# The second gate's logits taken from each weighed output tile of the first expert layer instead of from a pass over the stored activations

### What is the reference?

```python
N, D, E, F = 3072, 512, 8, 1024

def _moe_ref(x, w_gate, w_noise, noise, w1, w2):      # first layer: top 2 of 8
    ...
    for e in range(E):
        for k in range(2):
            mask = top2[:, k] == e
            h = np.maximum(x[mask] @ w1[e], 0.0)
            out[mask] += top2_w[mask, k, None] * (h @ w2[e])

def _moe2_ref(x, w_gate, w1, w2):                     # second layer: top 1 of 8
    logits = x @ w_gate
    expert_idx = np.argmax(logits, axis=1)
    logits_shift = logits - logits.max(-1, keepdims=True)
    probs = np.exp(logits_shift)
    probs /= probs.sum(-1, keepdims=True) + 1e-09
    gate_w = probs[np.arange(N), expert_idx]
    for e in range(E):
        mask = expert_idx == e
        h = np.maximum(x[mask] @ w1[e], 0.0)
        out[mask] = gate_w[mask, None] * (h @ w2[e])
```

### What was edited?

VectorE multiplies each weighed tile `y` by five of the gate's eight columns and sums along the row in one instruction each (`dots`, result in `accum_out`, the products themselves go to unused banks). GpSimd multiplies by the other three (`multiply`), and ScalarE sums these (`sums`). GpSimd then adds the 128 x 8 logits to `logits_d` in memory by the same row numbers as the tile (`add_logits`). The last two tiles take all eight columns on VectorE. ScalarE may not overwrite `y` before the dots and products of the tile before are done (`weigh`). The gate pass is gone: the logits are loaded once, in two transfers. The gate's columns are loaded broadcast to all partitions. GpSimd's loop scatters first and gathers after, and the products for nobody, the second layer's first steps and the low parts of its first four weight pieces stand in another order.

```diff
-GT = 4
-GROUPS = NT // GT
-UNITS = GROUPS * DC
+BY_DVE = 5
+BY_ACT = E - BY_DVE
...
-    def load(self, sp, u):
-
-        g, cc = divmod(u, DC)
-        if u >= self.AHEAD:
-            sp.wait_ge(self.sem("g_turned"), u - self.AHEAD + 1)
-        rows = self.x2_d[(g * GT + 1) * P:((g + 1) * GT + 1) * P, cc * P:(cc + 1) * P]
-        sp.dma_start(self.x_in[u % self.AHEAD][:, :, :], rows.rearrange("(i p) c -> p i c", p=P))\
-          .then_inc(self.sem(f"g_in{u % self.AHEAD}"), 16)
...
+    def load_logits(self, act, b):
+
+        lo, hi = AT2[b], AT2[b] + COUNT2[b]
+        rows = self.logits_d[(lo + 1) * P:(hi + 1) * P, :].rearrange("(t p) e -> p t e", p=P)
+        act.dma_start(self.lg[:, lo:hi, :], rows).then_inc(self.sem(f"g_lg{b}"), 16)
...
-    def product(self, pe, u):
...
-        out = self.ps_l[g % 2][0:2 * E, :]
-        pe.matmul(out, self.w_both[:, cc, :, :].rearrange("p a e -> p (a e)"), self.x_hi[u % 4][:, :],
-                  start=(cc == 0), stop=False)
-        pe.matmul(out, self.w_high[:, cc, :, :].rearrange("p a e -> p (a e)"), self.x_lo[u % 4][:, :],
-                  start=False, stop=(cc == DC - 1)).then_inc(self.sem("g_p"), 1)
...
+            sp.wait_ge(sem("place_done"), 3)
+            x.load_cols(sp, gate_rows)
             x.load_rest(sp)
 
-            sp.wait_ge(sem("x2_whole"), 1)
-            for u in range(UNITS):
-                g.load(sp, u)
...
             x.gather(pool, EARLY)
+            m = x.tiles_but_one(pool)
             x.scatter(pool, 0)
-            m = x.tiles(pool)
             pool.wait_ge(s("xt_done"), EARLY + 1)
             x.keep_gate(pool, EARLY)
             x.gather(pool, EARLY + 1)
+            x.multiply(pool, 0)
+            pool.wait_ge(s("xt_done"), EARLY + 2)
+            x.keep_gate(pool, EARLY + 1)
+            x.gather(pool, EARLY + 2)
+            x.add_logits(pool, 0)
             x.pool_loop(pool, 1, m)
-            pool.sem_inc(sem("x2_whole"), 1)
...
+            x.all_added(pool, m)
...
             pe.sem_inc(z.s("turned"), 2)
-            pe.wait_ge(sem("g_w"), 2)
-            g.keep_busy(pe, 10, 1)
-            for u in range(-3, UNITS - 4):
-                g.transposes(pe, u + 3)
-                if u < -1:
-                    g.keep_busy(pe, 1, 1)
-                if u >= 0:
-                    g.product(pe, u)
-                if u >= 2 and (u - 2) % DC == DC - 1:
-                    g.back(pe, (u - 2) // DC)
-            g.transposes(pe, UNITS - 1)
-            g.keep_busy(pe, 1, 1)
+            g.keep_busy(pe, 30, 0)
             g.ranks(pe, 0)
-            g.keep_busy(pe, 1, 1)
-            g.back(pe, 4)
-            g.product(pe, UNITS - 4)
-            g.keep_busy(pe, 3)
+            g.keep_busy(pe, 4)
             for i in range(3):
                 pe.wait_ge(sem("g_hot"), i + 1)
                 g.early_places(pe, i * 4, i * 4 + 4)
+                g.keep_busy(pe, 1)
             pe.wait_ge(sem("g_hot_pool"), 1)
             pe.wait_ge(sem("g_hot"), 4)
             g.early_places(pe, 12, 16).then_inc(sem("g_placed"), 1)
-            g.keep_busy(pe, 2)
-            g.product(pe, UNITS - 3)
-            g.product(pe, UNITS - 2)
-            g.product(pe, UNITS - 1)
-            g.keep_busy(pe, 1, cols=256)
-            g.back(pe, 5)
-            g.keep_busy(pe, 1)
+            g.keep_busy(pe, 6)
+            g.ranks(pe, 1)
+            g.keep_busy(pe, 3)
             pe.wait_ge(sem("g_place_read"), 1)
             z.x_transposes(pe, 0)
-            g.ranks(pe, 1)
+            g.keep_busy(pe, 2)
+            z.first_product(pe, 0)
+            z.x_transposes(pe, 1, second=True)
             pe.wait_ge(sem("g_hot"), 5)
             g.places(pe, 0, COUNT2[0])
-            z.first_product(pe, 0)
-            z.x_transposes(pe, 1, second=True)
             pe.wait_ge(sem("g_hot"), 6)
             g.places(pe, COUNT2[0], NT).then_inc(sem("g_placed"), 1)
-            g.keep_busy(pe, 4)
             z.first_product(pe, 1)
...
 
-            for u in range(UNITS - 2):
-                g.high(act, u)
-                if u >= 7 and (u - 7) % DC == 0:
-                    g.copy_lt(act, (u - 7) // DC)
-            g.exp(act, 0)
-            g.high(act, UNITS - 2)
-            g.high(act, UNITS - 1)
-            g.copy_lt(act, 4)
-            g.copy_lt(act, 5)
             for j in range(NSTAGE):
                 act.wait_ge(sem(f"stage_in{j}"), (E + 1) * (16 * NCHUNK // NSTAGE) + 16)
                 act.activation(weights[:, 2 * NCHUNK + j, :], stage[:, j, :], ACT.Copy).then_inc(sem("w_high"), 1)
+            act.wait_ge(s("logits_whole"), 1)
+            g.load_logits(act, 0)
+            g.load_logits(act, 1)
+            g.exp(act, 0)
+            g.exp(act, 1)
             z.high_x(act, 0)
-            g.exp(act, 1)
             z.high_x(act, 1)
             z.park(act, 0)
...
-            for u in range(UNITS - 4):
-                g.low(dve, u)
-                if u >= 8 and (u - 8) % DC == 0:
-                    g.copy_logits(dve, (u - 8) // DC)
-            g.copy_logits(dve, 3)
+            for j in range(NSTAGE):
+                early_low(j)
             g.choose(dve, step, 0)
-            g.low(dve, UNITS - 4)
             g.probs(dve, step, 0)
...
-            for u in range(UNITS - 3, UNITS):
-                g.low(dve, u)
-            g.copy_logits(dve, 4)
             step(dve.scalar_tensor_tensor(out=g.late[:, :], in0=g.total[:, 0:1], scalar=float(EARLY2 * P),
                                           in1=g.total[:, 0:1], op0=ALU.max, op1=ALU.subtract))
-            g.hot_places(dve, 0, 10)
-            g.copy_logits(dve, 5)
             g.choose(dve, step, 1)
-            g.hot_places(dve, 10, COUNT2[0]).then_inc(sem("g_hot"), 1)
+            g.hot_places(dve, 0, COUNT2[0]).then_inc(sem("g_hot"), 1)
+            g.probs(dve, step, 1)
+            g.slots(dve, step, 1)
             z.low_x(dve, 0)
-            g.slots(dve, step, 1)
             g.hot_rows(dve, COUNT2[0], NT)
             g.hot_places(dve, COUNT2[0], NT).then_inc(sem("g_hot"), 1)
-            g.probs(dve, step, 1)
...
+    def load_cols(self, sp, rows):
+
+        for to, frm in ((self.cols_wide, rows[0:E - 2, :]), (self.cols_rest, rows[E - 2:E, :])):
+            sp.dma_start(to[:, :, :], frm.unsqueeze(0).to_broadcast([P, *frm.shape]))\
+              .then_inc(self.sem("cols_in"), 16)
+
+    def multiply(self, pool, t):
+
+        s = self.s
+        pool.wait_ge(self.sem("cols_in"), 32)
+        pool.wait_ge(s("y_ready"), t + 2)
+        for i in range(BY_ACT):
+            pool.wait_ge(s("summed"), t * BY_ACT + (i + 1))
+            pool.tensor_tensor(self.prods[i % 2], self.y[:, 0:DM], self.cols[BY_DVE + i], ALU.mult)\
+                .then_inc(s("multiplied"), 1)
+
+    def sums(self, act, t, lo, hi):
+
+        s = self.s
+        act.wait_ge(s("logits_free"), t + 2)
+        for i in range(lo, hi):
+            at = BY_DVE + i
+            act.wait_ge(s("multiplied"), t * BY_ACT + (2 * BY_ACT + i + 1))
+            act.activation(self.prods[i % 2], self.prods[i % 2], ACT.Copy, accum_out=self.logits[:, at:at + 1])\
+               .then_inc(s("summed"), 1)
+
+    def dots_done(self, t, more=0):
+
+        return t * BY_DVE + (3 * BY_DVE + len(self.ps_unused) - 1 + more)
+
+    def dots(self, dve, t, n=BY_DVE, end=False, last=False, more=0):
+
+        s, y, logits = self.s, self.xg_b if end else self.y, self.logits_end if end else self.logits
+        dve.wait_ge(self.sem("cols_in"), 32)
+        dve.wait_ge(s("y_ready"), t + 2)
+        if not end:
+            dve.wait_ge(s("logits_free"), t + (1 if last else 2))
+        unused = self.ps_unused
+        at = BY_DVE + more + (BY_DVE if last else 0) if end or last else 0
+        for e in range(n):
+            dve.wait_ge(s("dotted"), t * BY_DVE + (2 * BY_DVE + more + e))
+            dve.scalar_tensor_tensor(out=unused[(at + e) % len(unused)][:, :], in0=y[:, 0:DM], scalar=1.0,
+                                     in1=self.cols[e], op0=ALU.mult, op1=ALU.mult,
+                                     accum_out=logits[:, e:e + 1]).then_inc(s("dotted"), 1)
+
+    def add_logits(self, pool, t, end=False, by_dve=False, more=0):
+
+        s, to_row, logits = self.s, self.to_row_end if end else self.to_row, self.logits_end if end else self.logits
+        if not (isinstance(t, int) and t == 0):
+            pool.wait_ge(s("logits_added"), t * 16)
+        if end:
+            pool.sem_inc(s("logits_free"), 1)
+        pool.wait_ge(s("dotted"), self.dots_done(t, more))
+        if not by_dve:
+            pool.wait_ge(s("summed"), t * BY_ACT + (BY_ACT + 2))
+        pool.nop(nofuse=True)
+        at = bass.IndirectOffsetOnAxis(ap=to_row[:, 0:1].bitcast(U32), axis=0)
+        pool.indirect_dma_start(self.logits_d, at, logits[:, :], None, bounds_check=NPAD - 1,
+                                oob_is_err=True, compute_op=ALU.add).then_inc(s("logits_added"), 16)
...
```

(134 more changed lines are left out.)

76 lines of the change are left out of this document (27 added, 49 removed).

### What does the profiler show before the change?

The page is one execution under the profiler, slowest core; times in us unless marked ns, Lnnn a source line. Parts: engine busy times, 40 slices in busy tenths (PEclk is TensorE's granted clock), DMA queues, the critical chain, the costliest instruction groups (busy, mean ns, idle before and its releaser), DMA issues. The chain is left out here.

```text
span 1137.5 us, 29741 instructions
## 1 busy us (share of the span) xinstructions
PE 1083.8 (95%) x7969; PEld 875.7 (77%) x7970; DVE 641.5 (56%) x1348; ACT 272.1 (24%) x528; POOL 333.5 (29%) x486
## 2 busy tenths in 40 slices
PE   5988888999999999999999999989999999999997
PEld 4767676888888888888888888856678888877786
DVE  2778696463553643634636446317886236666863
ACT  3556311121212121212121212115211221112112
POOL 2004443332232322323323323220133223333332
PEclk9999899999999999999999999999999999999999
DMA  8999937786775875866858666559287547777973
GB/s 318 327 382 357 324 118 202 208 246 182 213 213 139 218 207 145 246 174 179 235 151 228 198 154 197 139 132 241 83 263 233 183 137 214 239 233 233 292 230 109
DMA packets 126990, 242.33 MB, mean 213 GB/s; under 512 B 17454, under 2 KB 70878, under 8 KB 126960
## 3 DMA queue, kind: packets, MB, share of 16 engines
q1 hardware_dynamic: 48608, 108.84, 29.3%
q10 hardware_dynamic: 61728, 90.25, 24.7%
q0 software_dynamic: 16624, 42.88, 17.1%
HBM read 165.97 MB, written 76.73 MB: 213 GB/s over the span
## 5 line engine op out<-in xcount | busy, mean ns | idle before, releaser
L1632 PE MATMUL moe_ps_h<-weights,moe_x_hi 128*128 (+1 forms) x640 | 251.4, 393 | 4.0 <-DVE moe_h_turned L1741 2.1
L1632 PE MATMUL moe_ps_y<-weights,moe_h_hi 128*128 (+1 forms) x616 | 247.5, 402 | 6.3 <-issue 3.9
L1633 PE MATMUL moe_ps_h<-weights,moe_x_hi 128*128 (+1 forms) x640 | 249.6, 390 | 0.0
L1633 PE MATMUL moe_ps_y<-weights,moe_h_hi 128*128 (+1 forms) x616 | 240.4, 390 | 0.0
L1750 DVE SCALAR_TENSOR_TENSOR moe_h_lo<-moe_h_moved,moe_h_hi 128x256 fp32r<-128x256 f32 x308 | 110.3, 421 | 227.5 <-ACT moe_h_hi L1712 227.4
L1637 PE MATMUL moe_ps_h<-weights,moe_x_lo 128*128 (+1 forms) x640 | 171.5, 390 | 0.1
L1712 ACT ACTIVATE moe_h_hi<-moe_h_moved 128x1024 fp32r<-128x1024 f32 x77 | 81.7, 1062 | 365.1 <-PE moe_ps_y L1637 294.2
L150 DVE TENSOR_TENSOR weights<-stage,weights (+1 forms) x128 | 156.7, 1225 | 19.7 <-DVE weights L144 19.7
L1637 PE MATMUL moe_ps_y<-weights,moe_h_lo 128*128 (+1 forms) x616 | 152.1, 389 | 0.0
L1632 PEld LDWEIGHTS moe_ps_h<-weights,moe_x_hi 128*128 128x128 f32 x640 | 120.6, 188 | 34.7 <-issue 7.8
L1741 DVE STREAM_TRANSPOSE moe_h_turned<-moe_ps_h 128x512 f32<-128x512 f32 x160 | 107.5, 699 | 58.1 <-issue 33.4
(11 more groups left out here) (273 smaller groups left out, 887.9 us busy)
## 6 DMA issues: line engine op xcount, KB each, us to landing
stage<-in_w SPq DMA_DIRECT2D x128, 512.0 KB, 4.6
h_d<-moe_h_turned ACTq DMA_DIRECT2D x80, 512.0 KB, 3.1
moe_h_moved<-h_d ACTq DMA_DIRECT2D x320, 128.0 KB
v_sb<-in_v SPq DMA_DIRECT2D x24, 520.0 KB, 5.7
k_sb<-in_k SPq DMA_DIRECT2D x24, 368.0 KB, 5.7
x_d<-zero SPq DMA_DIRECT2D x27, 260.0 KB, 5.8
q_sb<-in_q SPq DMA_DIRECT2D x24, 256.0 KB, 4.5
x_d<-x_sb ACTq DMA_DIRECT2D x24, 256.0 KB, 5.6
```

The lines of the kernel that those rows point to most:

```text
L1632: pe.matmul(out, a_hi, b_hi, start=(i == 0), stop=False)
L1633: pe.matmul(out, a_hi, b_lo, start=False, stop=False)
```

### How long did it take before?

| | us |
|---|---|
| median of 3 runs | 1142.91 (1139.82 to 1144.98) |
| profiled execution, its own time | 1139.21 |
| its span in the profile | 1137.5 |
| TensorE busy | 1083.8 (95%) |
| VectorE busy | 641.5 (56%) |
| GpSimd busy | 333.5 (29%) |
| ScalarE busy | 272.1 (24%) |

### Faster or slower?

Change in run time: +25.7%.

The changed kernel takes 1434.04 us (median of 4 runs, 1431.94 to 1439.15) against 1141.37 us before (median of 4 runs): 1.257 times as long, 95% interval 1.252 to 1.262.

The account below looks back on a forecast made before the run. TensorE was taken to bound the first layer's loop, and a chain from last scatter to first product the stretch between layers. The sum was 1142.9 - 11 + 4 = 1136 us, range 1125 to 1155.

Parts of the forecast that it names:

- The loop's price: First layer's loop: extra VectorE and GpSimd work, mostly taken up by slack, charged at 4 us in all.
- slack of about 5 us: First layer's loop: said to take up most of the added dots, products and add on VectorE and GpSimd.
- the very same landing behind the last tile: Between the layers: the last add to memory takes 1.6 us to issue and some 3 us to land.
- The strongest way to end slower: First layer's loop: GpSimd's tile outlasts TensorE's; 0.5 us on each of 50 tiles gives 1157 us; slower overall 0.25.
- The products' price: GpSimd in the first layer's loop: three products a tile, estimated at 1 to 1.4 us each.
- that of a dot: VectorE: 0.67 us with a little more for the sum; five add 3.5 to 4 us a tile.
- VectorE's load: First layer's loop: five dots join an 11.3 us tile; with three weight pieces split, VectorE's sum passes the tile time.
- The stretch between the layers: Last scatter to second layer's first product: gate pass removed, ranks 9.6 us sooner, about 11 us gained.
- the thirty products for nobody: Between the layers: they stand ahead of the ranks and take 26.2 us, so ranks come at 779.5 at the earliest.
- The choice of experts: Between the layers: comes at 772 to 777 us, after the add to memory and the load of the logits; before, 786.32.
- the last dots: Between the layers, VectorE: eight dots take 6 us and end some 11 us after the last product.

### Why was the prediction wrong?

**The main cause.** GpSimd's work of one tile of the first layer became a closed round of about 17 us, and the loop runs by it in place of TensorE's 11.2 us: scatter 2.15 us, three products 3.9 us, gather 4.0 us, the add to the logits 1.3 us ahead and 1.9 to 2.5 us to issue, and 3.2 to 4.2 us until it had landed (until its data were in memory and GpSimd knew), each behind the one before. With the wait for the landing out of the round the kernel took 1323.4 us in place of 1434.0, and its loop of 53 tiles 777 in place of 893; with the three products and ScalarE's sums of them left out and the landing still waited for, the loop took 674 us; with both out 609, against 584 before.

**The loop's price, forecast 4 us, was 309 us.** The prediction called GpSimd close to full and let slack of about 5 us take most of that up. That is the step that failed: GpSimd's round was never added up. GpSimd waited 6.3 us a tile for ScalarE and TensorE before the change, so 5 us of its 11.4 were its own, and the change adds 3.9 for products and over 3 for the add with what is ahead of it. That alone makes 12. Most of what it takes to get from there to 17 is the landing, 3.6 us a tile on average, which was in no sum for the loop, although the prediction took 3 us for the very same landing behind the last tile. With the prediction's own prices the sum would have been 5, three products of 1 to 1.4, 1.6 for the add and 3 for its landing: 12.6 to 13.8 us a tile, well over TensorE's 11.3. A wait of GpSimd for its own transfer counts as its work: behind it, in its own order, stood the next tile.

**The strongest way to end slower named the right engine and gave its round the wrong size.** It said that GpSimd's tile (scatter, three products, gather, an add that waits for the dots) would be longer than TensorE's by 0.5 us, which gives 1157 us. It was longer by 5.9 us a tile, and the landing was not in its list. It was also priced as if the round stood at TensorE's time already and would pass it by a little.

**The products' price was right** (1.0 to 1.4 us forecast, 1.3 us from start to start), and so, nearly, was that of a dot, one multiplication by a column of the gate with its sum on VectorE (forecast somewhat over 0.67 us; 0.65 us from start to start, eight in 5.2 us). Single prices don't make the sum of a round.

**VectorE's load**, which the prediction put first, is the small part: with neither landing nor products in the round, four of the five dots of each tile were worth 13 us of the loop (609 us with them, 596 without, single runs on two chips).

**That VectorE and GpSimd get in each other's way** was not thought of. In the changed kernel itself it shows little, one copy of a weight piece over 2 us in the loop, because VectorE stood waiting meanwhile. It sets what a repair can bring: with only the wait for the landing moved out of the round, 17 copies of 0.69 us took 4.8 us, and the loop came to 14.9 us a tile and not to 13.4. That the copies make up the difference is read from the timeline and wasn't tested by itself. With only ScalarE's three sums moved behind its activation `x_hi`, for which TensorE waits, 46 dots took 5.3 us, and the kernel took 1446 us.

The Trainium skill, page "SBUF — State Buffer", section "Who interferes with whom", says that these two engines share one pair of ports as an exclusive lock, which a VectorE instruction takes with two inputs in SBUF or in a two-port mode, and that whoever issues first keeps the other out for its whole instruction. The traces agree as to which instructions are held: dots and copies of weight pieces were, while in the kernel with landing and sums both moved 31 low parts of `x`, with one input in PSUM, ran beside the products in their usual 0.65 to 0.69 us. They show one thing more: the loser waited through three products in a row, 5.0 us, and not through one of them. As to who goes first they don't bear the rule out: the 46 dots began some 0.3 us ahead of the first product in the records, and it was the dots that were held. GpSimd's scatter was being issued at that moment; whether that is what kept them out wasn't tested.

**The stretch between the layers** was forecast at 9.6 us sooner to the ranks (the tokens' order within their experts) and about 11 in all. Counted from the first layer's last product, the ranks came 10.0 us sooner and the second layer's first product 10.2; all behind that last product was 12.0 us shorter (372.2 us in place of 384.2). That the ranks would be held by the thirty products for nobody was right too: VectorE waited 8.6 us for them. The choice of experts itself came 13.8 us after the last product, sooner than the forecast 19 to 24 us: the last dots ended 6.6 us after that product and not 11.

### What carries over to other kernels?

Before work goes to an engine that seems idle, add up its whole round for one step, with every wait for its own transfers, and hold that against the step of the engine that bounds the loop; busy shares of 29% and 45% both hid it. A small transfer whose landing is waited for in each step costs its landing and not its bytes, so give it its own buffers and let the wait stand later: moved behind the first product of the next tile it gave back 116 us of the loop. And elementwise work on GpSimd has to be placed against VectorE's instructions with two inputs in SBUF and its copies from SBUF, which three products in a row held up for as long as they ran.

### What did the runs show of the hardware?

- An indexed add of 128 rows of 32 bytes took 1.6 to 2.6 us of GpSimd to issue. Where each tile waited for its landing, that wait was 3.3 to 4.0 us (medians of three kernels) and 7.2 at most (3.0 to 6.5 us from issue to landing in the changed kernel, median 4.2). The scatter of the same 128 rows at 2 KB takes 1.6 us to issue: the rows' size hardly counts. The Trainium skill, page "DMA: Bandwidth & Descriptors", section "Anatomy of one DMA — SWDGE (gpsimd) path", puts a fixed cost of about 2.0 us on a transfer from GpSimd's queue, most of it the receipt of the write; by that, as an estimate, the landing here would be near 2 us, and it was twice that.
- Three products of 128x512 on GpSimd held a VectorE instruction of 0.7 us mostly for 4 to 5.3 us (2.4 to 5.8 us among those over 2), whichever it was, a copy with one input in SBUF or a dot with two. The low parts of `x`, with one input in PSUM and one in SBUF, and the transposes into `h_turned`, with their input in PSUM, kept their 0.65 to 0.72 us beside the products: with landing and sums both moved, 31 and 7 of them ran there.
- GpSimd's copy of the gate's column, 0.19 us before, took 0.5 us in the changed kernel and about 1.0 us with ScalarE's sums moved. What lengthened it wasn't tested; it begins before the product ahead of it has ended in the records.
- The sum along the row costs VectorE a second short instruction (`DVE_READ_ACCUMULATOR`, 0.14 us), but that one overlaps with the next dot, so dots follow each other at 0.65 us.
- After TensorE had waited 3.4 us for `x_hi`, its next eight products took mostly 0.63 us each in place of 0.39 us; the granted clock was 0.50 (1.2 GHz) from 520 to 523 us and 1.00 (2.4 GHz) from 524 to 530. Over the changed loop it was 0.89 on average. Waiting costs a second time, though here TensorE didn't set the pace.
